# More filler products in the first slot's opening, and a routing table loaded one slot later

### What does this kernel compute?

```python
def _moe_ref(x, w_skip, w_gate, w1, w2):
    do_compute = x @ w_skip > 0
    xc = x[do_compute]
    logits = xc @ w_gate
    e_idx = np.argmax(logits, axis=1)
    # gate_w: the softmax's share of the chosen expert
    for e in range(E):
        mask = e_idx == e
        h = np.maximum(xc[mask] @ w1[e], 0.0)
        y[mask] = gate_w[mask, None] * (h @ w2[e])
    out = x.copy(); out[do_compute] = xc + y
# the second mixture: logits = normalised(x) @ normalised(emb).T / tau,
# the same experts' sum over all rows, without the "x +"
```

### What does the change do?

In the first slot's opening, the unit products behind the first half's turns go from 5 to 14, those behind the second half's from 5 to 9. In phase 1 the load of `routing` is issued in the body of slot 1 instead of slot 0, after the loads of the slot that follows. Its wait names the same stores as before (`oldest` in slot 1 is the last slot but one of phase 0, so its count is one higher).

```diff
-WARM = (28, 14, 5)
+WARM = (28, 14, (14, 9))
...
                     weights.load(sp, nxt, slot, e)
-                if ph.n == 1 and slot.at == 0:
+                if ph.n == 1 and slot.at == 1:
                     for s in range(SUB):
-                        sp.wait_ge(before.ph.scattered[s], before.j * 16 + 16)
+                        sp.wait_ge(oldest.ph.scattered[s], oldest.j * 16 + 32)
                         sp.sem_inc(weights.carrier, 1)
                     sp.dma_start(routing[:, :, :], xbuf[:, DM:].rearrange("(u t) e -> t u e", t=P)
                                  ).then_inc(routing_loaded, 16)
...
             for s in range(SUB):
                 pe.wait_ge(head.ph.gathered[0][s], 16)
                 turn_x(head, s)
-                for n in range(WARM[2]):
+                for n in range(WARM[2][s]):
                     pe.transpose(pU[0][:, n % 4 * P:(n % 4 + 1) * P], ident[:, :], ident[:, :])
```

### What does the profiler show before the change?

One profiled execution on the slowest core, in us unless ns is written; L12 is line 12 of the kernel. 1 busy time (PEld: TensorE's weight loads), 2 busy tenths in 40 slices (PEclk: granted clock), 3 DMA queues, 4 the chain that ended last, 5 costly groups with the idle time before them and its releaser, 6 DMA issues.

```text
span 797.5 us, 17481 instructions
## 1 busy us (share of the span) xinstructions
PE 700.3 (88%) x6568; PEld 622.7 (78%) x6568; DVE 655.5 (82%) x1241; ACT 476.1 (60%) x660; POOL 213.5 (27%) x185
## 2 busy tenths in 40 slices
PE   0577786199999999948999999999999999999997
PEld 0323232188888888837999998998999999999997
DVE  7999999989999999966979767857897796676672
ACT  7869998667666766552566554646554545544541
POOL 3000001111111111005253566533334222243422
PEclk9889998589999999978999999999999999999999
DMA  7563732018843333457576766775575756756730
GB/s 194 164 207 126 246 126 107 14 52 148 168 118 118 105 94 117 148 106 217 183 252 201 251 214 208 262 221 192 202 237 174 252 188 205 245 200 186 251 135 30
DMA packets 90900, 136.85 MB, mean 172 GB/s; under 512 B 22474, under 2 KB 70070, under 8 KB 90656
## 3 DMA queue, kind: packets, MB, share of 16 engines
q1 hardware_dynamic: 83680, 119.54, 48.8%
q0 software_dynamic: 7168, 16.64, 5.9%
HBM read 124.15 MB, written 14.01 MB: 173 GB/s over the span
## 4 chain that ended last, share of the span: by engine, by line
PE 48%; DVE 4%; DMA 2%; issue 1%; ACT 1%; POOL 0%; POOLq 0%; SPq 0%; DVEq 0%
PE banks L1394 23%; PE banks L1351 22%; PE banks L1337 2%; DVE mix_spot L1587 1%; DVE w_lo L981 1%; DMA raw<-w1b 1%; DMA mix_rows<-xbuf,lists 1%; DVE mix_hT_lo L1686 0%; DMA xbuf<-mix_y,to_scatter 0%; PE banks L1329 0%; ACT mix_hT_hi L1434 0%; DVE mix_y L1710 0%; ACT w_hi L970 0%; POOL to_scatter L1227 0%; POOLq L1100 0%
## 5 line engine op out<-in xcount | busy, mean ns | idle before, releaser
L1351 PE MATMUL banks<-mix_xT_hi,w_hi 128*128 128x240 f32 x576 | 158.9, 276 | 0.6 <-DVE mix_xT_lo L1695 0.6
L1351 PE MATMUL banks<-mix_xT_lo,w_hi 128*128 128x240 f32 x576 | 158.8, 276 | 0.0
L1351 PE MATMUL banks<-mix_xT_hi,w_lo 128*128 128x240 f32 x576 | 158.7, 276 | 0.0
L1394 PE MATMUL banks<-w_hi,mix_hT_hi 128*128 128x384 f32 (+3 forms) x384 | 135.7, 353 | 3.7 <-DVE mix_hT_lo L1686 3.7
L1394 PE MATMUL banks<-w_lo,mix_hT_hi 128*128 128x384 f32 (+3 forms) x384 | 129.8, 338 | 0.0
L1394 PE MATMUL banks<-w_hi,mix_hT_lo 128*128 128x384 f32 (+3 forms) x384 | 129.8, 338 | 0.0
L1434 ACT ACTIVATE mix_hT_hi<-banks 128x480 fp32r<-128x480 f32 x96 | 54.7, 571 | 110.8 <-PE banks L1351 107.6
L1351 PEld LDWEIGHTS banks<-mix_xT_hi,w_hi 128*128 128x128 f32 x576 | 109.5, 190 | 0.9 <-issue 0.8
L1351 PEld LDWEIGHTS banks<-mix_xT_hi,w_lo 128*128 128x128 f32 x576 | 109.5, 190 | 0.0
L1351 PEld LDWEIGHTS banks<-mix_xT_lo,w_hi 128*128 128x128 f32 x576 | 109.5, 190 | 0.0
L1686 DVE SCALAR_TENSOR_TENSOR mix_hT_lo<-banks,mix_hT_hi 128x480 fp32r<-128x480 f32 x96 | 62.8, 655 | 50.1 <-ACT mix_hT_hi L1434 50.1
(11 more groups left out here) (230 smaller groups left out, 1430.5 us busy)
## 6 DMA issues: line engine op xcount, KB each, us to landing
raw<-w1b SPq DMA_DIRECT2D x16, 1536.0 KB, 7.6
raw<-w2b SPq DMA_DIRECT2D x16, 1536.0 KB, 6.6
A<-w2a_t SPq DMA_DIRECT2D x8, 1536.0 KB, 8.4
raw<-w1a SPq DMA_DIRECT2D x8, 1536.0 KB, 7.8
raw<-w2a SPq DMA_DIRECT2D x8, 1536.0 KB, 7.0
ring<-a SPq DMA_DIRECT2D x9, 864.0 KB, 5.1
qk<-q SPq DMA_DIRECT2D x48, 96.0 KB, 2.3
qk<-k SPq DMA_DIRECT2D x48, 96.0 KB, 2.3
```

The source lines that it names most:

```text
L1351: last = pe.matmul(pU[g % TURNS][:, n * N:(n + 1) * N], w1p[m][:, b, c, f * P:(f + 1) * P], xT[s][:, c, 0:N], start=(c == 0 and (s, m) == ...
L1394: last = pe.matmul(pD[0:m, half, 0:ph.width], hT[s][:, f, half * P:half * P + m], w2p[w][:, b, f, 0:ph.width], start=(f == 0 and (s, w) == ...
```

### How fast was the old version?

| what | before |
|---|---|
| time, median of 3 runs (lowest to highest) | 799.79 us (797.27 to 800.61) |
| profiled execution: its own time, span | 799.45 us, 797.5 us |
| TensorE products busy, share of span | 700.3 us, 88% |
| VectorE, ScalarE busy | 655.5 us, 476.1 us |
| mean granted TensorE clock | 0.953 of full |
| five unit products behind a half's turns | 0.71 us |
| first half's turns start, second half's turns start, first product of slot 0 | 363.15, 365.89, 367.60 us |
| ScalarE's wait for the first weights of the third slot of phase 1 | 3.2 us |
| VectorE done with raw first weights of the second slot of phase 1 | 521.67 us |
| routing table issued, landed after | 525.76 us, 4.4 us |
| VectorE reads the routing table | 550.62 us |
| first product of slot 1 of phase 1 | 529.95 us |
| TensorE's waits for VectorE in that slot | 1.14 and 0.58 us |

### What happened to the run time?

Change in run time: -0.36%.

The changed kernel takes 795.69 us (median of 10, 794.68 to 796.69) against 797.98 us for the kernel before (median of 10, 796.82 to 800.61). The ratio is 0.9964, with a 95% interval of 0.9952 to 0.9976: about 2.9 us gained. It goes with the means (798.51 and 795.65 us); the medians differ by 2.3 us. The median of the three that were known at the prediction, 799.79 us, lies in the upper one. The changed kernel's ten lie in one group. The profiled executions took 799.45 us (before) and 795.03 us (after), and their spans are 797.5 and 793.0 us, so the two traces differ by 4.5 us, more than the means or the medians do.

A forecast was written before the change was run, and what follows sets the result against it. The prediction took TensorE to set the end at both places. Gains of 1.7 us (unit products) and 2.4 us (routing table) sum to 4.1 us off 799.8, giving 795.7 us, range 793.4 to 798.6.

The forecast's parts named there:

- The table: Phase 1, routing load issued one slot later: third slot's first weights no longer held behind it; gain 2.4 us.
- The unit products: First slot's opening: added products keep TensorE nearly always busy, so the clock stays at its upper level; gain 1.7 us.
- The cost of the added products: First slot's opening: nine more products (1.28 us) fit in 1.65 us idle; four later ones cost at most 0.1 us.

### Why was the prediction right in its range and wrong in its sum?

**The main cause of the gain is the routing table's later load.** With that alone the kernel took 794.87 us, ratio 0.9964, exactly the whole change's ratio; timed once more on another chip, 794.94 us beside the whole change's 795.40. On top of it the longer run of unit products shows no gain: the means there are 795.29 and 795.34 us, and six and eight times tell them apart only to some 0.7 us. Alone, with the table loaded as before, the products gain 0.7 us (ratio 0.9991, interval 0.9982 to 1.0). The profiles say the same: from the reading of the first slot's first group to the end, five executions with the table later took 425.7 to 426.0 us, whatever the products, and the two with the table as before 427.5 and 428.0 us.

**Range.** 795.7 us was forecast, in 793.4 to 798.6, and 795.69 us was measured. The match of the middle is luck, as two errors cancelled: the forecast started from 799.79 us, while ten executions of the kernel before have a median of 797.98, and it took off 4.1 us where the ratio gives 2.9 us and the medians 2.3 us.

**The table: step right.** It was said that its issue, which waits for the stores of phase 0, keeps the third slot's first weights behind it, that TensorE loses 2.4 us by it, and that one slot later it is still in time. The traces show 19.53 us for that slot before and 17.12 after, with ScalarE's wait of 3.2 us gone and the table landed about 8 us ahead of its reader. What costs is both the wait and the transfer, by one profiled execution of each: with the wait alone put back the slot took 18.10 us, with both put back beside the same unit products 18.94 us. The table comes in pieces of 36 bytes, and they move slowly: from 528 to 530 us the trace before has the DMA engines busy throughout at 113 GB/s, and from 532 to 536 us, with the weights alone, at 391 to 400 GB/s. The Trainium skill, DMA: Bandwidth & Descriptors, Specifications, gives 512 bytes as the least transfer for the full rate. The trace agrees, in so far as pieces of 36 bytes fall far short of that rate.

**The unit products: mis-sized term.** 1.7 us was put down for them, read from one trace in which TensorE stood idle 1.65 us before the second half's turns and the clock then fell to 0.50 for the slot's first products. The mechanism is right: after the change the profiled execution keeps 1.00 there, and the slot's first group takes 2.29 us instead of 3.87 to be read. But by the times the fall is absent from most executions: with 5 and 5 products and the table later, a profiled execution of 797.26 us has it and one of 794.14 us has not. Of 54 times of the kernel before, 16 lie in an upper group, some 2 us above the rest, and of 16 with the table's later load alone, 4 do. The profiled execution of the kernel before took 799.45 us, a time of the upper group, so the term priced the rarer case as if it were every one. A quarter to a third of 2 us is about 0.6 us (an estimate), and 0.7 us was measured with the products alone.

**The cost of the added products: step wrong.** It was said that nine of them fit in the idle 1.65 us and that the rest cost at most 0.1 us. That holds where the opening is like the profiled one. In three of the four profiled executions with 14 and 9 products the clock was still 0.50 at the turns; there the fourteen took 2.85 to 2.99 us instead of 1.69, the second half's turns followed them with no wait for their rows (in the one that was the whole change, side by side, the fourteen are in the chain that ended last), and they put the first group's reading at 10.8 to 11.0 us after the first gather's issue. With 5 and 5, where the rows landed early, it was 9.05 us. Counted from the start of the span, the three were read at 369.38 to 369.95 us, that one at 368.42 us, and the two with 5 and 5 products and a fall of the clock at 371.43 and 371.47 us. So what the products save in the upper group they give back in the lower one: side by side on one chip, times 0.7 us apart instead of 2.9 us, with the same mean. That early rows are what makes the lower group rests on one profiled execution, and what 5 and 5 products take in an opening at the lower clock was not profiled. Why the second half's turns could start 3.2 us after their gather's issue in two executions and 4.3 to 4.6 us after it in three was not settled.

The Trainium skill, TensorE: Matmul & The Clock Gate, Part 1 (The HAM clock gate), calls the number of products that run at the lower clock variable from run to run of the same kernel. The trace agrees: over code that is the same up to the first turns, the clock was at 1.00 by 362 us in five profiled executions and came up only between 365 and 366 us in three. The three, all with 14 and 9 products, had issued the first gather earliest, at 358.56 to 359.00 us from the start of the span, the five at 359.37 to 359.84 us. No run moved that moment alone, so whether it decides the clock stays open.

### What carries over to other kernels?

A load on a shared, in-order queue costs what stands behind it. Before placing one, ask which wait it brings along and which transfer its small pieces will precede; here one wait and 108 KB in pieces of 36 bytes, put behind the weights, gave 2.4 us in the traces. A gap seen in one trace is one draw: before filling it, see whether the profiled time is typical of all the times of that kernel. Filler products ahead of real work take longer when the clock is at its lower level (fourteen took 2.85 to 2.99 us here instead of 1.69), so make them short enough for the shortest gap, not for the one profiled.

### What did the hardware show that was not expected?

- The same opening met the clock at 1.00 in five traces and at 0.50 in three, though the code up to it is the same. The three are those that reached the opening earliest, by 0.4 to 1.3 us. Fourteen unit products took 1.69 us in one case and 2.85 to 2.99 us in the other.
- In the kernel before, the load of 1.5 MB issued right behind the table held the sync engine's queue for 2.42 us, where the same load elsewhere holds it for 0.37, and landed after 9.71 us. In the changed kernel the next load comes some 8 us behind the table, and its issue takes 0.37 us again.
